# First network: who squares the hidden activations, ScalarE or VectorE

**Profile.** How to read it: one execution, slowest core, us unless ns; L and a number is a source line. 1 busy time by engine, 2 the same in 40 slices (tenths; PEclk the granted TensorE clock), 3 DMA queues, 4 the chain that set the end, 5 groups by cost and what they waited for, 6 DMA issues and landing times.

```text
span 1747.6 us, 27309 instructions
## 1 busy us (share of the span) xinstructions
PE 1692.1 (97%) x9576; PEld 1377.9 (79%) x9576; DVE 986.3 (56%) x1514; ACT 430.7 (25%) x696; POOL 479.1 (27%) x718
## 2 busy tenths in 40 slices
PE   5899999999999999999999999999999999999997
PEld 4678888888888888888888888877887788778875
DVE  4774756666575746574434355564556555555551
ACT  1222222222222222222232121232113211322121
POOL 5977677777677100000500100011000100000001
PEclk8899999999999999999999999999999999999999
DMA  7534434343444312112424565516553555435521
GB/s 166 149 86 116 118 108 113 97 130 99 122 104 117 62 44 42 48 34 78 139 73 123 148 204 146 157 42 216 146 156 86 186 146 151 121 98 158 144 71 38
DMA packets 267564, 200.14 MB, mean 115 GB/s; under 512 B 202656, under 2 KB 202656, under 8 KB 265376
## 3 DMA queue, kind: packets, MB, share of 16 engines
q1 hardware_dynamic: 248672, 132.18, 29.9%
q0 software_dynamic: 17600, 57.69, 10.2%
q10 hardware_dynamic: 1152, 8.39, 1.1%
HBM read 155.19 MB, written 42.99 MB: 113 GB/s over the span
## 4 chain that ended last, share of the span: by engine, by line
PE 92%; DVE 3%; SPq 1%; issue 1%; DMA 0%; ACT 0%; POOL 0%; DVEq 0%; ACTq 0%
PE acc L472 39%; PE hb L472 36%; PE ab L472 15%; SPq L286 1%; PE ab L514 1%; PE ab L490 1%; DVE tmp L933 1%; DMA kn<-in_k 0%; DVE tmp L911 0%; DVE hid L936 0%; POOL out L451 0%; PE acc L501 0%; DVE total L907 0%; DVE y_out L1024 0%; DVE hid L1042 0%
## 5 line engine op out<-in xcount | busy, mean ns | idle before, releaser
L472 PE MATMUL hb<-x,w 128*128 128x512 f32 x1728 | 420.1, 391 | 5.7 <-DVE kt L885 4.4
L472 PE MATMUL acc<-hid,w 128*128 128x512 f32 x1728 | 425.0, 395 | 0.3 <-DVE hid L936 0.3
L472 PEld LDWEIGHTS hb<-x,w 128*128 128x128 f32 x1728 | 324.3, 188 | 75.4 <-DVE kt L885 5.2
L472 PEld LDWEIGHTS acc<-hid,w 128*128 128x128 f32 x1728 | 320.4, 188 | 69.7 <-issue 0.7
L472 PE MATMUL acc<-w,hid 128*128 128x512 f32 x1296 | 304.8, 390 | 5.4 <-DVE y_out L1024 3.5
L472 PEld LDWEIGHTS acc<-w,hid 128*128 128x128 f32 x1296 | 242.6, 188 | 58.8 <-ACT y_out L801 5.1
L933 DVE TENSOR_TENSOR tmp<-tmp 128x512 f32<-128x512 f32 x144 | 117.9, 819 | 286.1 <-ACT tmp L735 266.5
L451 POOL DMA_DIRECT2D out<-y_out x72 | 38.0, 530 | 829.2 <-ACT y_out L801 826.0
L472 PE MATMUL hb<-xc,w_slot 128*128 128x512 f32 x1008 | 248.6, 392 | 9.0 <-DVE gated L1053 5.6
L472 PE MATMUL ab<-xc,w_slot 128*128 128x512 f32 x1008 | 246.3, 389 | 0.0
L472 PEld LDWEIGHTS hb<-xc,w_slot 128*128 128x128 f32 x1008 | 189.1, 188 | 52.1 <-DVE gated L1053 7.2
(11 more groups left out here) (102 smaller groups left out, 1389.9 us busy)
## 6 DMA issues: line engine op xcount, KB each, us to landing
w_slot<-sums SPq DMA_DIRECT2D x384, 256.0 KB, 2.8
sums<-cut_out POOLq DMA_DIRECT2D x96, 256.0 KB, 3.0
vn<-in_v SPq DMA_DIRECT2D x144, 64.0 KB, 2.4
out<-y_out POOLq DMA_DIRECT2D x72, 128.0 KB, 2.7
qn<-in_q SPq DMA_DIRECT2D x128, 64.0 KB
kn<-in_k SPq DMA_DIRECT2D x128, 64.0 KB
mid<-y_raw ACTq DMA_DIRECT2D x8, 1024.0 KB, 3.9
b_raw<-mid POOLq DMA_DIRECT2D x4, 2048.0 KB, 11.9
```

The costliest lines, as they stand in the source:

```text
L472: mm = nc.tensor.matmul(dst, stat[a], mov[b], start=first and i == 0, stop=last and i == 2, skip_group_check=more)
```

**Starting point.**

| what | value |
|---|---|
| time, median of 3 runs (lowest, highest) | 1745.89 us (1745.54, 1748.8) |
| the profiled execution: its own time, span in the trace | 1749.58 us, 1747.6 us |
| TensorE matmuls busy | 1692.1 us, 97% |
| VectorE busy | 986.3 us, 56% |
| ScalarE busy | 430.7 us, 25% |
| GpSimd busy | 479.1 us, 27% |
| chain that ended last | PE 92%, DVE 3%, SP's queue 1%, issue 1% |
| L933, the product on VectorE, 144 times | 117.9 us, mean 819 ns |
| L936, the subtraction on VectorE, 144 times | 115.7 us, mean 803 ns |
| L735, relu on ScalarE, 144 times | 86.1 us, mean 598 ns |
| L738, square with rounding on ScalarE, 144 times | 91.1 us, mean 633 ns |

**Reference program.**

```python
def _attn_ref(q, k, v):                     # (8, 8, 576, 64) each, chunks of 64 tokens
    scores = scale * np.matmul(q_c, k_c.transpose(0, 1, 2, 4, 3))
    scores = scores - np.max(scores, axis=-1, keepdims=True)
    attn = np.exp(scores)
    attn = attn / (np.sum(attn, axis=-1, keepdims=True) + 1e-09)
    out = np.matmul(attn, v_c)

def _moe_ref(x, w_in, w_out):               # 4608 tokens, 512 -> 2048 -> 512
    h = np.maximum(x @ w_in, 0.0)
    return (h * h @ w_out).astype(np.float32)

def _moe2_ref(x, w_gate, w_val, w_out):     # 4608 tokens, 512 -> 1536 -> 512
    g = x @ w_gate
    silu = g * (1.0 / (1.0 + np.exp(-g)))
    return (silu * (x @ w_val) @ w_out).astype(np.float32)
```

**Modification.** Before, ScalarE took relu into `tmp0` and squared it with rounding into the upper half, and VectorE took the product in fp32 into `tmp1` and subtracted. After it, ScalarE takes relu, squares in fp32 into `tmp1`, and copies `tmp1` with rounding into the upper half; VectorE only subtracts. The square now waits for the previous block's subtraction (`h_lo`), the relu no longer for the previous upper half.

```diff
         def _(act):
             act.sem_inc(h_relu, 2)
             act.sem_inc(h_hi, 1)
+            act.sem_inc(h_sq, 1)
...
             def relu_square(t, f):
                 act.wait_ge(h_psum, F1 * t + f + 1)
                 act.wait_ge(h_sq, F1 * t + f + 1)
-                act.wait_ge(h_hi, F1 * t + f + 1)
                 nc.scalar.activation(tmp0[:, :], hb[f % 2][:, :], ACT.Relu).then_inc(h_relu, 1)
                 act.wait_ge(h_relu, F1 * t + f + 3)
+                act.wait_ge(h_lo, F1 * t + f + 1)
+                nc.scalar.activation(tmp1[:, :], tmp0[:, :], ACT.Square).then_inc(h_sq, 1)
+                act.wait_ge(h_sq, F1 * t + f + 2)
                 act.wait_ge(y_step, F1 * t + f + 1)
-                nc.scalar.activation(hid1[:, f % RING1, 0, :], tmp0[:, :], ACT.Square).then_inc(h_hi, 1)
+                nc.scalar.activation(hid1[:, f % RING1, 0, :], tmp1[:, :], ACT.Copy).then_inc(h_hi, 1)
...
         def _(dve):
-            dve.sem_inc(h_sq, 1)
             dve.sem_inc(h_lo, 1)
...
-            def square_cut(t, f):
-                dve.wait_ge(h_relu, F1 * t + f + 3)
-                dve.wait_ge(h_lo, F1 * t + f + 1)
-                nc.vector.tensor_tensor(tmp1[:, :], tmp0[:, :], tmp0[:, :], ALU.mult).then_inc(h_sq, 1)
-                dve.wait_ge(h_sq, F1 * t + f + 2)
+            def cut_hidden(t, f):
                 dve.wait_ge(h_hi, F1 * t + f + 2)
                 nc.vector.tensor_tensor(hid1[:, f % RING1, 1, :], tmp1[:, :], f32(hid1[:, f % RING1, 0, :]),
                                         ALU.subtract).then_inc(h_lo, 1)
```

More of the change, by code:

```diff
@@ L941, in tile1 @@
                     if kind == "H" and (f < F1 or more):
-                        square_cut(t, f)
+                        cut_hidden(t, f)
                     for c, part in behind(place) if more else []:
@@ L978, in _ @@
             for f in range(LAG):
-                square_cut(0, f)
+                cut_hidden(0, f)
             with dve.Fori(0, PAIRS) as j:
```

**Forecast.** The prediction took TensorE to bound the first network's steady part; 5.3 us gained at the first tile's start less 1.2 us at eight tile ends gave 4.1 us, so 1741.8 us, range 1738.6 to 1745.9.

**Outcome.** Change in run time: -0.23%.

| | kernel before | kernel after |
|---|---|---|
| median of 9 runs each (lowest, highest) | 1746.5 us (1745.54, 1750.82) | 1743.33 us (1742.41, 1745.18) |
| ratio, 95% interval | | 0.9977, 0.9967 to 0.9987 |
| profiled execution: its own time, span | 1749.58, 1747.6 us | 1742.47, 1740.4 us |
| VectorE busy | 986.3 us | 872.0 us |
| ScalarE busy | 430.7 us | 520.9 us |

The kernel is 0.23% faster. The first network ends later than the text ahead of the prediction says (about 830 us): in the trace of the kernel before its last hidden activation is computed at 890.2 us, and its last matmul begins at 897.9 us. On the page of the kernel after the square is L738, the added copy L741, and the VectorE product is gone. The columns are those of the table of costly groups: busy time, mean of one, idle time before and its releaser.

A forecast was written before the change was run, and what follows sets the result against it.

The forecast's parts named there:

- in the steady part TensorE is the bound: First network, steady part: twelve-matmul blocks follow at 2.7 us without TensorE waits; shortening VectorE's share is worth nothing directly.
- the start of the first tile brings 5.3 us: First tile's start: without the product K is turned earlier, saving 2.4 to 4.4 us of waiting; likeliest together 5.3 us.
- the clock: First tile, behind TensorE's idle time for K: slow matmuls lose 2.6 us, which the change saves in part.
- the 69.8 to 72.1 us that were forecast: First tile: time at which K is turned after the change, against 70.1 when TensorE wants it.
- the third ScalarE pass puts off x: End of each tile but the last: copy of x 0.63 us later, stall some 0.15 us, eight times, costs 1.2 us.
- 5.3 - 1.2 = 4.1 us: Whole kernel: gain at the first tile's start less the cost at eight tile ends, 4.1 us faster.
- the rival in the prediction: 32 attention units: longer ScalarE chain makes K or x 0.5 us late, start gains nothing: 16 us, 1762; slower 0.05.

**Why the time was predicted right, and its cause was not.**

The main cause of the gain is not the work that was taken off VectorE but the 145 instructions that its code lost. The loop of the second network, which the diff doesn't touch, came to lie elsewhere, and behind the start of its second round VectorE no longer stood without an instruction. The rest of the span behind the last hidden block, which is nearly all second network, takes 857.4 to 859.6 us in the four traces with VectorE's loop at its old place and 853.2 to 854.5 us in the four with it at the new one, whichever engine squares. By the means, 858.1 and 853.9, that is 4.2 us. The longest of them, the kernel after with added waits, lost some 1.5 us at a second such pause; without it the mean at the old place is 857.5, and the difference 3.6 us. The whole measured difference is 3.2 us (medians of the first comparison) to 4.0 us (medians of the second, 1747.54 and 1743.52). Added waits that moved the code alone gave the kernel before a ratio of 0.9975 (0.9966 to 0.9984), and took the kernel after back to 0.9996 (0.9984 to 1.0008). So with the code at the same place the times of the two kernels can't be told apart: 0.9996 at the old one, and at the new one 0.9975 for the kernel before beside 0.9977 and 0.998 for the kernel after.

Point by point:

- **Held: in the steady part TensorE is the bound, and work moved between ScalarE and VectorE brings nothing directly.** VectorE's busy time fell by 114.3 us (986.3 to 872.0) and ScalarE's rose by 90.2 us (430.7 to 520.9); the stretch of the tiles behind the start became no shorter (793.0 to 793.5 us before, 794.3 to 795.6 us after).
- **Mis-sized: the start of the first tile brings 5.3 us, 2.4 to 4.4 us from the wait for the transposed K and part of 2.6 us from the clock.** The wait for K did fall, from 4.4 us to 2.0 in two traces of the kernel after, but only to 3.4 in the trace with added waits and to 3.5 in a variant that changed only the order of work at the tile ends; both have the same code at the start. In the first pair of traces the clock behind it gave about 1 us back (three matmuls in 1.13 us instead of 1.65, twelve in 3.90 instead of 4.48). K was turned 16.5 us behind the first relu instead of 18.8, which is 72.1 us when the first relu is put where the kernel before has it: the late edge of the 69.8 to 72.1 us that were forecast. And the sum stopped at K. VectorE's queue goes on through shift, sums, normalization and the transposed probabilities; the wait for these was 2.3 us in the two traces with 2.0 us for K, against 0.7 and 1.8 us in two of the kernel before. From the first relu to the scores of the second attention unit the start gained 2.1 us between the first two traces (41.6 to 39.5), and 2.5 us between the second ones (43.1 to 40.6). That a wait is only the first place where a late queue shows was shown by moving the transposition of Q and K ahead in the kernel before: the wait for K vanished, the next one grew to 6.9 us, and the kernel was slower (ratio 1.0016, 1.0006 to 1.0026).
- **Held: the third ScalarE pass puts off x, the attention's output that the first network takes in, at each tile's end, 1.2 us in eight ends.** From the scores of the second unit to the last relu the kernel before takes 793.0 to 793.5 us, the kernel after 794.6 and 795.6, and 794.3 with its code moved: 0.8 to 2.6 us more. With x taken ahead of the rounding copy on ScalarE, and ahead of the hidden block's subtraction on VectorE, the same stretch took 793.4 us. The steps at single tile ends, matmul against matmul in the first two traces, were 0.12 to 0.22 us, where 0.15 was forecast.
- **The failed step is therefore the sum itself: 5.3 - 1.2 = 4.1 us, with nothing outside the first network.** From the first to the last relu the means are 835.95 us for the kernel before (its two traces and the one with moved code) and 835.07 us for the kernel after (likewise): 0.9 us gained instead of 4.1, and not clear of chance, as the traces of one kernel differ by up to 2.1 us there. The pause in the second network, worth some 4 us, was not thought of. That the two sums are nearly equal is chance; the time fell into the range, the reason for it did not.
- **Not an effect of the change: the first 50 us.** The first relu began anywhere from 51.5 to 55.6 us in eight traces, whichever kernel ran (51.5 to 55.6 us before, 51.6 to 53.3 us after). The 2.8 us between the first two traces belong to these executions; what moves the first relu was not looked into.

Of the rival in the prediction, a longer ScalarE chain that makes K or x late in each of 32 units, only the small form at the tile ends came true. Nor is the pause chance, as was thought after the first pair of traces: it is there in each of four traces with the old place and in none of four with the new one.

What exactly makes the old place bad is not settled. In the four traces with the old place VectorE's records show no instruction for 3.7 to 5.3 us at the first return of the loop and for 2.9 to 4.0 us at the second, each time between its first and its second operation, and each time it goes on 1.7 to 1.8 us behind the start of an 8 KB packet of one instruction queue (in the kernel before at 1186.75 and 1188.51 us). With the new place such packets are moved too, and VectorE doesn't stop. The Trainium skill, "Runtime: NRT & Kernel Launch", section "Instruction fetch mechanics", says: "Branching breaks sequential prefetch." The traces agree in so far as VectorE is without an instruction for about 3.1 us at the loop's return, in the kernel after as well (3.08 us ahead of its first operation there); the second pause, of 4.0 us, hangs on where the code lies. Only three places of the loop were tried, its start at instruction 592 (pause), 447 and 703 (none), and the last two lie 256 instructions apart; so which places are bad was not measured.

**What to carry to other kernels.**

A difference of 0.2% can come from where the untouched code lies: lay the two traces side by side instruction by instruction, and if the step stands in a part that the change doesn't touch, at a loop's return and with "issue" as the cause, shift the code alone by instructions that do nothing before crediting the change. When a late engine releases a wait, follow its queue to its next consumer before counting the wait as gained: a queue that is late for K is late for what follows. An added pass costs at the consumer with the least slack, and taking the urgent operation ahead of it cost nothing here (793.4 us from the scores of the second attention unit to the last relu instead of 794.3 to 795.6).

**What the runs showed of the hardware.**

- A pause of VectorE by the place of its code: 3.2 to 4.7 us idle with cause "issue" ahead of the second operation behind a loop's first return in four traces, gone when the code ahead of it was 145 instructions shorter or 111 longer. TensorE waited 2.5 to 3.5 us there, and 0.9 us without the pause; its mean granted clock over 1150 to 1210 us was 0.97 in the kernel before against 1.00 in the kernel after.
- In twelve executions the kernel after with added waits, which has its loop at the old place, took 1742.8 to 1752.5 us, four of them under 1744.3; the kernel before with added waits, which has it at the new one, 1742.6 to 1744.4 in all eleven. The unlucky place also spreads the times. The pause's length differs between traces, and in this kernel it cost time at the second return as well (TensorE waited 2.6 us); whether it is missing in the quick executions was not traced.
- A subtraction of 128x512 in fp32 with two operands took 2.91 us on VectorE beside a GpSimd subtraction of 2.39 us, and 0.69 us alone; a transposition with one operand took 0.66 us beside a GpSimd subtraction of 2.68 us. One instruction with a single tensor operand was held up too: adding a constant to 128x8 elements took 1.65 us (37.95 to 39.60 us in the kernel before), ending just behind a GpSimd subtraction (39.57), and 0.17 us alone. The Trainium skill, "GPSIMD Engine Reference", section "1. Specifications", names this contention for VectorE instructions with two SBUF inputs or in a 2-port perf mode; the traces agree for two inputs, and no run here shows in which mode the addition ran.
